# Sparse attention, expert mixture and channel mix in one kernel: other PSUM banks for output and sigmoid tiles, other slots for the gate, two blends, two value tiles and the last reciprocals

**Profiler page.** One profiled execution on the slowest core, in us unless ns is written; L12 is line 12 of the kernel. 1 busy time (PEld: TensorE's weight loads), 2 busy tenths in 40 slices (PEclk: granted clock), 3 DMA queues, 4 the chain that ended last, 5 costly groups with the idle time before them and its releaser, 6 DMA issues.

```text
span 554.0 us, 9685 instructions
## 1 busy us (share of the span) xinstructions
PE 535.5 (97%) x3270; PEld 428.6 (77%) x3270; DVE 386.3 (70%) x809; ACT 337.7 (61%) x730; POOL 19.5 (4%) x36
## 2 busy tenths in 40 slices
PE   7889999999999999999999999989999999999997
PEld 6677767677777777588877988758978978988986
DVE  2787777777777777643656458667899993992581
ACT  2787778777777777835676555666755740830410
POOL 2000000000000000110040101010100000000000
PEclk8999999999999999999999999999999999999999
DMA  6665546555555544124222421105221001001001
GB/s 171 175 148 140 146 124 155 140 142 141 142 141 142 141 115 142 39 62 92 58 57 58 122 66 26 37 6 163 63 76 38 20 1 58 1 1 57 1 0 58
DMA packets 28026, 47.97 MB, mean 87 GB/s; under 512 B 4612, under 2 KB 14168, under 8 KB 27864
## 3 DMA queue, kind: packets, MB, share of 16 engines
q1 hardware_dynamic: 27592, 46.74, 32.0%
q10 hardware_dynamic: 400, 0.79, 0.6%
HBM read 20.72 MB, written 4.76 MB: 46 GB/s over the span
## 4 chain that ended last, share of the span: by engine, by line
PE 72%; DVE 12%; ACT 7%; issue 4%; DMA 3%; SPq 1%; POOL 0%; DVEq 0%; ACTq 0%
PE mixed L577 11%; PE turned L557 9%; PE score L544 7%; PE score L1566 6%; PE score L545 5%; PE score L1082 5%; PE mixed L1566 5%; PE side L1566 4%; PE turned L1566 4%; PE mixed L1082 3%; PE mixed L1189 2%; PE turned L1164 2%; DVE sq L1696 2%; DVE sq_l L1702 2%; PE side L1082 2%
## 5 line engine op out<-in xcount | busy, mean ns | idle before, releaser
L731 DVE TENSOR_REDUCE smin<-score 128x1 f32<-128x768 f32 x96 | 91.8, 956 | 35.0 <-PE score L545 31.7
L642 ACT ACTIVATE prob<-score,sbias,ssc 128x768 f32<-128x768 f32 x96 | 95.3, 993 | 13.2 <-DVE sbias L734 10.6
L656 ACT COPY probT<-turned 128x384 f32<-128x384 f32 x144 | 63.7, 477 | 37.1 <-PE turned L557 37.0
L557 PE MATMUL turned<-ident,prob 128*128 128x128 f32 x576 | 78.7, 272 | 0.7 <-ACT probT L656 0.6
L544 PE MATMUL score<-arena 128*128 128x384 f32 x192 | 74.4, 387 | 3.5 <-ACT prob L642 3.2
L557 PEld LDWEIGHTS turned<-ident,prob 128*128 128x128 f32 x576 | 68.3, 140 | 5.5 <-issue 1.7
L577 PE MATMUL mixed<-probT,v_nat 128*64 128x384 f32 x360 | 68.0, 499 | 0.0
L545 PE MATMUL score<-arena 128*128 128x384 f32 x192 | 64.8, 338 | 0.0
L544 PEld LDWEIGHTS score<-arena 128*128 128x128 f32 x192 | 36.0, 188 | 34.9 <-issue 28.2
L1288 ACT ACTIVATE e_prob<-score,e_smin 128x128 f32<-128x128 f32 (+5 forms) x48 | 30.5, 636 | 23.6 <-DVE e_smin L1392 23.2
L1710 DVE RECIPROCAL res<-res 128x512 f32<-128x512 f32 x12 | 40.2, 3354 | 0.4
(11 more groups left out here) (171 smaller groups left out, 1043.7 us busy)
## 6 DMA issues: line engine op xcount, KB each, us to landing
arena<-arena SPq DMA_DIRECT2D x45, 192.0 KB, 3.3
arena<-early SPq DMA_DIRECT2D x32, 192.0 KB, 3.4
early<-early SPq DMA_DIRECT2D x32, 192.0 KB, 3.0
qk<-in_qT_dram SPq DMA_DIRECT2D x16, 192.0 KB, 3.5
v_nat<-in_v_dram SPq DMA_DIRECT2D x8, 384.0 KB, 3.2
out_dram<-res SPq DMA_DIRECT2D x12, 256.0 KB, 2.0
qk<-in_kT_dram SPq DMA_DIRECT2D x15, 192.0 KB, 3.7
rinv_b<-rinv_rows_d SPq DMA_DIRECT2D x28, 96.0 KB, 2.7
```

Of the source, the lines that this page charges most:

```text
L557: ins = pe.transpose(turned[half][:, j * P:(j + 1) * P], prob[s % 2][:, half, j * P:(j + 1) * P], ident[:, :])
L642: act.activation(prob[s % 2][:, :, :], score[s % 2][:, :, 0:HALF], ACT.Exp, bias=sbias[:, s % 2, :], scale=ssc[:, s % 2, :], accum_out=ssu ...
L656: act.copy(*turned_copy(p, s, half)).then_inc(probT_act, 1)
L731: dve.tensor_reduce(smin[:, b, :], score[b][:, :, 0:HALF], AX.XY, ALU.min).then_inc(min_ready, 1)
```

**Starting point.**

| | before |
|---|---|
| median of three runs | 555.26 us |
| the profiled execution: time / span | 555.84 us / 554.0 us |
| granted TensorE clock, mean | 0.997 |
| TensorE (PE) busy | 535.5 us, 97% |
| VectorE (DVE) busy | 386.3 us, 70% |
| ScalarE (ACT) busy | 337.7 us, 61% |
| PE waits for ACT's sigmoid exponentials (L1566 from L1653) | 0.9 us in 2 waits |
| PE waits for copies of output tiles (L1082 from L1435 and L1303) | 1.2 us in 3 waits |

**Computes.**

```python
# 1. attention in buckets: 2 sequences, 8 heads, 768 tokens, head size 64
mask = q_bucket[:, :, :, None] == k_bucket[:, :, None, :]
scores = np.where(mask, scale * np.matmul(q, k.transpose(0, 1, 3, 2)), -1000000000.0)
attn = softmax(scores) @ v                      # softmax written out in the reference
# 2. four causal attention experts on x = attn (2, 768, 512), the best 2 of 4 by a gate
logits = x @ w_gate
out += mask[..., None] * w[:, :, kk:kk + 1] * (softmax_causal(q_e @ k_e.T) @ v_e @ wo[e])
# 3. channel mix, x_prev is x shifted by one token
xk = mu_k * x + (1.0 - mu_k) * x_prev
xr = mu_r * x + (1.0 - mu_r) * x_prev
k = np.maximum(xk @ w_k, 0.0)
v = k * k @ w_v
r = 1.0 / (1.0 + np.exp(-(xr @ w_r)))
return r * v
```

**Change tried.** Five places change. The turns of the last reciprocals go from slots 2 and 3 to 4 and 5 of the last attention step. The last two value tiles of sequence 0 go from slots 1 and 2 of expert group 0 to 2 and 8, its gate from slot 5 to 10. The scaled tokens and sums of the first two channel-mix blends (`NOW_AT`) go from slots 6 and 7 of group 3 to 3 and 4, their splits (`BLEND_AT`) from 7 and 8 to 6 and 7. The O tiles of group 4 use four banks in turn instead of two. The sigmoid tiles have three banks instead of two, the third shared with key groups 3 and 7.

```diff
--- before.py
+++ after.py
@@ -267,7 +267,7 @@
 
             def spread_at(p):
 
-                return () if p < 1 else (2, 3) if p == PAIRS else (2,)
+                return () if p < 1 else (4, 5) if p == PAIRS else (2,)
 
             def stored_at(p):
 
@@ -906,12 +906,12 @@
                 g, s = (g, s - 2) if s >= 2 else (g - 1, s + SLOTS - 2)
                 return (g, s) if e_scores_in(g) and s < SLOTS else None
 
-            GATE_AT = {(0, 5): 0, (2, 10): 1}
+            GATE_AT = {(0, 10): 0, (2, 10): 1}
             WO_AT = {(0, 4): 0, (0, 9): 1}
             LOT_AT = {(LAST, 2): [0], (LAST, 6): [1, 2], (LAST, 7): [3], (LAST, 8): [4, 5],
                       **{(LAST, 9 + n): [6 + n] for n in range(LOT_V - 6)}}
-            NOW_AT = {(LAST - 1, NT): 0, (LAST - 1, NT + 1): 1, (LAST, 1): 2, (LAST, 2): 3}
-            BLEND_AT = {(g, s + 1): c for (g, s), c in NOW_AT.items()}
+            NOW_AT = {(LAST - 1, 3): 0, (LAST - 1, 4): 1, (LAST, 1): 2, (LAST, 2): 3}
+            BLEND_AT = {(LAST - 1, NT): 0, (LAST - 1, NT + 1): 1, (LAST, 2): 2, (LAST, 3): 3}
 
             proj_bank = [side, mixed]
 
@@ -942,7 +942,7 @@
                 if g == -1:
                     return dict(zip(slots(g), V[:4]))
                 if g == 0:
-                    return dict(zip(range(1, 3), V[4:]))
+                    return dict(zip((2, 8), V[4:]))
                 if g == LAST:
                     return dict(zip(range(store_at(g)[1] + 1, 2 * DC + store_at(g)[1] + 1), O))
                 if g % 2 == 0 and g > 0:
@@ -1012,8 +1012,15 @@
                     by = kept_by_act(g, c)
                     eng.wait_ge(out_kept_act if by else out_kept, c_out[by](g, c))
 
+            def spare_bank(g, s):
+
+                n = s - store_at(LAST)[1] - 1
+                return turned[n % 4 - 2][:, :] if g == LAST and n % 4 >= 2 else score[s % 2][:, 1, :]
+
             def last_spare(g, s):
 
+                if g == LAST and s - store_at(LAST)[1] - 1 >= 2:
+                    return (g, spares_of(g)[s - 4]) if s - 4 in spares_of(g) else None
                 got = [(f, c) for f in E_STEPS for u, c in spares_of(f).items() if (f, u) < (g, s) and u % 2 == s % 2]
                 return got[-1] if got else None
 
@@ -1193,7 +1200,7 @@
                             ins.then_inc(e_mixed, 1)
 
                 def fill_spare(g, s, c):
-                    bank = score[s % 2][:, 1, :]
+                    bank = spare_bank(g, s)
                     if last_spare(g, s):
                         wait_kept(pe, *last_spare(g, s))
                     if c[0] == "V":
@@ -1301,7 +1308,7 @@
                             a, m = c[1:]
                             act.wait_ge(spare_filled, c_spare(g, c))
                             act.copy(xT[:, (g // 2 - 1) * DC + m, 1 + a * HALF:1 + (a + 1) * HALF],
-                                     score[s % 2][:, 1, 0:HALF]).then_inc(out_kept_act, 1)
+                                     spare_bank(g, s)[:, 0:HALF]).then_inc(out_kept_act, 1)
                         if (g, s) in WO_AT:
                             c = WO_AT[g, s]
                             act.wait_ge(wo_loaded, 16)
@@ -1433,7 +1440,7 @@
                             b = (g - 1) // 2 if g % 2 == 1 else g // 2
                             dve.wait_ge(spare_filled, c_spare(g, c))
                             dve.tensor_copy(xT[:, (b - 1) * DC + m, 1 + a * HALF:1 + (a + 1) * HALF],
-                                            score[s % 2][:, 1, 0:HALF]).then_inc(out_kept, 1)
+                                            spare_bank(g, s)[:, 0:HALF]).then_inc(out_kept, 1)
                         for n in LOT_AT.get((g, s), []):
                             hi_, lo_ = early_lot_parts(n)
                             dve.wait_ge(split_hi, n + 1)
@@ -1459,7 +1466,8 @@
             sq_l = sb("sq_l", [P, FC, HALF], F32R)
             res = sb("res", [P, OT, DM], F32)
 
-            r_bank = [turned[0], turned[1]]
+            r_bank = [turned[0][:, 0:DM], turned[1][:, 0:DM], score[1][:, 1, 0:DM]]
+            assert OT == 3
             v_bank = [side, mixed]
 
             now_ready = sem("now_ready")
@@ -1577,6 +1585,8 @@
 
                         if f >= 4:
                             pe.wait_ge(relu_done, d_k(p, f - 4, i))
+                        elif p > 0 and f == 3:
+                            pe.wait_ge(sig_exp, d_t(p - 1, OT - 1, i))
                         elif p > 0:
                             pe.wait_ge(relu_done, d_k(p - 1, FC + f - 4, i))
                         w = slice(f * P, (f + 1) * P)
@@ -1592,11 +1602,12 @@
                     at = (0, (0, 1, DC - 1)) if p == 0 else (p - 1, (1, 1, DC - 1))
                     pe.wait_ge(mix_lo, d_mix(*at, i))
                     for t in range(OT):
-                        g = p * OT + t
-                        if g >= 2:
-                            pe.wait_ge(sig_exp, d_t(*divmod(g - 2, OT), i))
+                        if t == OT - 1:
+                            pe.wait_ge(relu_done, d_k(p, FC - 1, i))
+                        elif p > 0:
+                            pe.wait_ge(sig_exp, d_t(p - 1, t, i))
                         w = slice(t * P, (t + 1) * P)
-                        product(r_bank[g % 2][:, 0:DM],
+                        product(r_bank[t],
                                 [(m_h[m][1][:, c, w], m_l[m][1][:, c, w], wr_h[:, c, :], wr_l[c])
                                  for c in range(DC)]).then_inc(r_filled, 1)
                     pe.wait_ge(sq_lo, d_k(p, FC - 1, i))
@@ -1650,7 +1661,7 @@
                         if kind == "r":
                             act.wait_ge(r_filled, d_t(p, what, i))
                             act.wait_ge(res_free[what], i * 32 + 16 * (1 + p))
-                            act.activation(res[:, what, :], r_bank[(p * OT + what) % 2][:, 0:DM], ACT.Exp,
+                            act.activation(res[:, what, :], r_bank[what], ACT.Exp,
                                            scale=-1.0).then_inc(sig_exp, 1)
                         elif kind == "lots":
                             for n in what:
```

**Forecast.** With TensorE busy for 97% of the span, only what stands between its instructions could move. The terms, 0.25 + 1.5 + 2.8 - 2.5, made about 2 us longer: 557.2 us, range 554.0 to 559.0.

**Outcome.** The edit hardly moved the run time (+0.49%).

The changed kernel takes 558.63 us, the median of six runs (557.81 to 559.75), against 555.58 us for the kernel before (555.08 to 556.2, six runs beside them): a ratio of 1.0049, 95% interval 1.0039 to 1.0059, or 2.7 us longer (0.0049 x 555.58). The profiled execution took 557.81 us, with a span of 555.9 us and a mean granted clock of 0.996. It is the fastest of the six, so that the two traces differ by only 1.9 us in span.

What follows compares the result with a forecast made beforehand.

Steps and rivals of the forecast that it cites:

- the blends cost 2.8 us: Expert group 3, slots 3 to 6: product, add, minimum and copy form a chain; slot 6's transposes come later, about 2.8 us stay.
- the gate in slot 10 costs 1.5 us: Expert group 0: the gate holds back tile 11's minimum, transposes stop some 1.1 us, ScalarE's full stretch makes it 1.5.
- the last reciprocals cost 0.25 us: End of attention: the turns of the final reciprocals wait for ScalarE's casts, a loss of 0.25 us.
- the new banks give back 2.5 us of 3.0: Last expert group and channel mix: output and sigmoid banks remove waits of 3.0 us, of which 2.5 us count.
- The output tiles: Last expert group: with four banks instead of two, waits for copies go, a gain of about 2.0 us.
- The third sigmoid bank: First two passes of the channel mix: it takes away about 1.0 us.
- VectorE's product in the second pass: Channel mix: it must still free the bank of that pass's third value tile, so 2.5 of 3.0 us count.
- the 0.3 us of the forecast: Start of the channel mix: VectorE, saturated there, starts only some 0.3 us earlier.

**Why the prediction was right, and which terms were off.**

The forecast was 557.2 us, 2 us over the kernel before, in a range of 554.0 to 559.0 us; measured were 558.63 us, by the ratio 2.7 us over the kernel before. The order of the terms was right. Their closeness is in part luck: in the traces the losses came to 3.94 us, where 4.55 were forecast (0.25 + 1.5 + 2.8), and the gains to 2.07 us, where 2.5 were, and the two errors cancel in the sum.

**The main cause.** The kernel became 2.7 us slower (ratio 1.0049) because the scaled tokens and sums of the first two channel-mix blends went to slots 3 and 4 of the last expert group that scores tiles. There VectorE's sum stands ahead of the next tile's minimum in its program, and it waits for ScalarE's product, which stands behind the current tile's exponential. Minimum, exponential, product and sum, which ran beside each other, became one chain: VectorE stood still for 1.35 and 1.46 us before the two sums, and TensorE fell from 1.54 to 3.88 us behind the kernel before. Two runs show it. With the blends back in their old slots the ratio was 0.9995 (0.9987 to 1.0004). With only VectorE's sums one slot behind the products, the same work in the same group, it was 0.9991 (0.9982 to 1.0001). So it is the order of waits, and not the work added to these slots.

The place counts too. In the kernel before, the two sums stood in slots 6 and 7 ahead of a minimum as well, and VectorE waited there too for ScalarE's products, 1.03 and 0.67 us:

```profile
355.71 0.62 DVE L1420 SCALAR_TENSOR_TENSOR vg<-xT,one_mu,vg 128x384 f32<-128x384 f32 x1 [1.03 <-ACT vg L1319]
...
358.27 0.62 DVE L1420 SCALAR_TENSOR_TENSOR vg<-xT,one_mu,vg 128x384 f32<-128x384 f32 x1 [0.67 <-ACT vg L1319]
```

Yet TensorE recorded no wait there between 353.22 and 361.05 us: it had two output tiles (from 353.70 and 355.74) and a product of 2.16 us (357.49) to do meanwhile. That this other work is what hid the same order there is read from the trace; no run shows it by itself.

The Trainium skill, "PSUM — Partial Sum Buffer", section "Engine vs sequencer instructions", says: "ScalarE/VectorE/GpSimdE queues are strict FIFO." The trace agrees: with the blends moved, score tile 4 was finished by 352.5 us, and its minimum started at 353.59, after the sum that had waited 1.35 us and the copy behind that sum.

**Step: the blends cost 2.8 us.** Right in mechanism and place; the lag in the trace grows by 2.34 us. The forecast added up the chain's links, put the transposes that wait for it at 356.4 us in the time of the trace before, 3.2 us late, and let 2.8 us of that stay. The two transposes that waited for the chain started at 358.06, or 356.5 once the 1.54 us that TensorE was already behind are taken off. What followed took back more than the 0.4 us forecast: TensorE was 4.58 us behind at its next long product (362.07 against 357.49) and 3.88 us at the last score tile, 0.70 us less. The runs with and without the blends' move differ by 0.0054 of the time, 3.0 us, and since the two ratios are each known to about 0.001, 2.34 us lies just within that.

**Step: the gate in slot 10 costs 1.5 us.** Right: VectorE's gate takes 2.3 us there too, tile 11's minimum and a transposed copy come behind it, and TensorE stopped 1.03 us for that copy; the lag grew by 1.35 us from the first score tile of expert group 0 to a projection in slot 7 of group 1. With the gate and the value tiles put back the kernel's ratio was 1.0025 (1.0014 to 1.0036), 1.3 us less than with them moved. The gate and the value tiles were moved back together, but the trace tells their shares apart: TensorE was 0.25 us behind ahead of both moves and 0.22 us at the score tile just ahead of the gate's stop (275.75 against 275.53), so the value tiles cost nothing that stayed; at the score tile behind the stop it was 1.38 us behind (279.97 against 278.59), which makes 1.16 us for the stop, where 1.1 were forecast. The rest came behind it, at a wait for ScalarE's copy of the reciprocals that was 0.26 us longer (0.62 us in place of 0.36).

**Step: the last reciprocals cost 0.25 us.** Right. The turns are TensorE's transposes of the reciprocals, and the forecast let them wait for ScalarE's casts. The second turn waited 0.66 us for ScalarE's copy, which stood behind four casts of 3.04 us in all; before, the first turn had waited 0.47 us. From the last transposes of attention to the products behind both turns 5.34 to 5.35 us passed in the four traces with the moved turns and 5.08 to 5.09 us in the four with the old ones, 0.26 us less. Its effect on the time was not run alone. The first line is of the kernel before, the second of the changed kernel:

```profile
231.97 0.55 PE L520 MATMUL side<-ident,v_nat 128*128 128x128 f32 x3 [0.47 <-POOL v_nat L501]
```

```profile
235.49 0.52 PE L520 MATMUL side<-ident,v_nat 128*128 128x128 f32 x3 [0.66 <-ACT rinv_b L631]
```

**Step: the new banks give back 2.5 us of 3.0.** Here a term was mis-sized, and the place named for the limit was wrong. With the banks alone the kernel took 554.36 us against 556.25, ratio 0.9964 (0.9952 to 0.9977), which is 2.0 us; in the trace of the whole change the lag falls by 2.07 us. The output tiles gave 1.98 us, as forecast (2.0). The third sigmoid bank gave 1.48 us in the two passes (0.59 and 0.89), where 1.0 was forecast. Against that stand 0.20 us in the key groups and 1.19 us in the first value tile of the first pass, where the forecast took off 0.5 us. It named as the limit VectorE's product in the second pass, which frees the bank of that pass's third value tile. That product ended at 464.39 us (463.76 + 0.63) and the value tile behind it began at 464.66, without a wait in the records, though only 0.27 us later. The wait was in the first pass: 0.86 us for the low halves of the value weights, which VectorE computes after a reciprocal of 3.35 us. In the kernel before the two stood at

```profile
407.58 3.35 DVE L1710 RECIPROCAL res<-res 128x512 f32<-128x512 f32 x1
410.85 2.43 DVE L1673 TENSOR_TENSOR wv_l<-mlp_raw,wv_h 128x512 fp32r<-128x512 f32 x4
```

and in the changed one at 411.20 and 414.47, 3.62 us later, while TensorE at the start of that value tile was only 1.53 us later. Of the 3.90 us that TensorE was behind at the first output tile VectorE had made up only 0.28 us there, about the 0.3 us of the forecast, and a TensorE that came early waited for it.

**A gain that went into the next wait.** With four banks for the output tiles alone the kernel gained nothing (ratio 1.0003, 0.9994 to 1.0012): their waits went, and the wait for the sigmoid exponentials grew from 0.9 to 2.2 us. In that run's trace TensorE won 1.99 us at the output tiles and lost 1.38 us again at the third sigmoid tile of the first pass, whose bank ScalarE had yet to empty. With the third sigmoid bank alone the kernel gained 1.2 us (ratio 0.9979, 0.997 to 0.9988), with both kinds of banks 2.0 us (0.9964, 0.9952 to 0.9977); that the output banks add anything to the sigmoid bank is not shown, since these intervals overlap. The Trainium skill, "Perfetto Trace Analysis", section "Optimization Strategy", says that the same gap repeating on the engine that should be saturated can mean too little buffer for the next tile. The trace of the kernel before agrees for the output tiles: TensorE waited for copies of them three times, 1.2 us in all, and with four banks these waits were gone. The run with only these banks shows that a gap closed by buffers pays only as far as the engines behind it are also earlier.

**What stays open.** The parts add up to 1.9 us in the traces (0.25 + 1.35 + 2.34 - 2.07), and the ratio gives 2.7 us. The profiled execution of the changed kernel was the fastest of its six, 0.8 us under their median, and runs of one kernel spread over about 2 us, up to 1.0 us of it in attention, before any changed instruction (the last transposes there start at 230.56 to 231.57 us in the eight traces). So most of the 0.8 us between the two figures may be that spread; no run settles it.

**What to carry to other kernels.**

Before an operation is moved to an idle slot, look at what its engine does next: an operation that waits for another engine holds up everything behind it, and if that is the minimum or copy that feeds the other engine, the two take turns. What that costs depends on how much other work the engine behind them has at that place: in the old slots the same order cost nothing that shows. Let the consumer stand one slot behind its producer; that alone was worth 3.2 us here by the times, 2.45 us in the traces. Before a closed wait is counted as a gain, look for the next wait on the same path: the gain of four banks for the output tiles went whole into longer waits behind them.

**What was not expected.**

With the sums one slot later 1.5 to 2.3 us were expected back, and 3.2 came: the two sums of 0.6 us that stay ahead of VectorE's minima cost nothing that can be measured (0.9991, against 0.9995 with the blends in their old slots). With two ratios each known to about 0.001 the difference is 2.4 to 4.0 us, and its lower end is what the traces show (2.45 us).
